# Second products one group further behind the first ones, four gate buffers, and tile 0 in another order

**Profiler page.** How to read it: one execution, slowest core, us unless ns; L and a number is a source line. 1 busy time by engine, 2 the same in 40 slices (tenths; PEclk the granted TensorE clock), 3 DMA queues, 4 the chain that set the end, 5 groups by cost and what they waited for, 6 DMA issues and landing times.

```text
span 1315.5 us, 19346 instructions
## 1 busy us (share of the span) xinstructions
PE 1308.1 (99%) x6973; PEld 1182.3 (90%) x6973; DVE 1189.6 (90%) x852; ACT 1250.6 (95%) x1074; POOL 1067.6 (81%) x690
## 2 busy tenths in 40 slices
PE   9999999999999999999999999999999999999999
PEld 6899999999999999999999999999999999999998
DVE  8998988988989989889999889898898898898887
ACT  5999999999999999999999999999999999999997
POOL 5998988888888888888888888888888888888423
PEclk9999999999999999999999999999999999999999
DMA  8446454455454464455554544644544545444333
GB/s 259 90 119 141 99 120 102 117 126 123 96 117 111 117 141 102 116 105 120 120 126 98 118 104 117 141 108 111 111 117 117 130 98 123 96 114 105 84 73 73
DMA packets 35711, 151.46 MB, mean 115 GB/s; under 512 B 3952, under 2 KB 10864, under 8 KB 35696
## 3 DMA queue, kind: packets, MB, share of 16 engines
q0 software_dynamic: 18288, 99.88, 38.5%
q1 hardware_dynamic: 16976, 51.27, 11.1%
q10 hardware_dynamic: 432, 0.12, 0.0%
HBM read 38.80 MB, written 12.58 MB: 39 GB/s over the span
## 4 chain that ended last, share of the span: by engine, by line
PE 96%; POOL 3%; DVE 1%; DMA 0%; issue 0%; ACT 0%; SPq 0%; POOLq 0%; DVEq 0%
PE ops L854 50%; PE hps L844 44%; PE hps L791 1%; POOL prod L357 1%; POOL conv_row L360 1%; PE hps L797 0%; POOL second_row L370 0%; DMA xwin<-in_x_windows 0%; PE ops L918 0%; PE ops L807 0%; DVE gate L717 0%; POOL conv_row L357 0%; POOL den L386 0%; PE ops L812 0%; DVE den L757 0%
## 5 line engine op out<-in xcount | busy, mean ns | idle before, releaser
L854 PE MATMUL ops<-wo,gate 128*128 128x192 f32 x4072 | 694.3, 326 | 2.4 <-DVE xt_hl L677 2.0
L854 PEld LDWEIGHTS ops<-wo,gate 128*128 128x128 f32 x4072 | 673.0, 190 | 19.6 <-DVE xt_hl L677 2.4
L744 DVE SCALAR_TENSOR_TENSOR num<-num,coef,hps 128x1536 f32<-128x1536 f32 (+1 forms) x192 | 313.1, 1631 | 101.4 <-ACT num L592 100.4
L717 DVE SCALAR_TENSOR_TENSOR gate<-num,coef,den 128x1536 f32<-128x1536 f32 x191 | 396.4, 2075 | 1.8 <-ACT den L555 0.7
L360 POOL TENSOR_TENSOR conv_row<-conv_row,prod 128x768 f32<-128x768 f32 x150 | 326.3, 2175 | 11.7
L357 POOL TENSOR_TENSOR prod<-xwin,taps 128x768 f32<-128x768 f32 x180 | 325.0, 1806 | 2.5
L750 DVE SCALAR_TENSOR_TENSOR num<-num,coef,hps 128x1536 f32<-128x1536 f32 (+1 forms) x192 | 314.3, 1637 | 6.8
L592 ACT ACTIVATE num<-hps,coef 128x1536 f32<-128x1536 f32 (+1 forms) x192 | 269.4, 1403 | 0.0
L552 ACT ACTIVATE den<-den 128x1536 f32<-128x1536 f32 x191 | 259.0, 1356 | 7.1 <-DMA den<-beta 6.5
L555 ACT ACTIVATE den<-den 128x1536 f32<-128x1536 f32 x191 | 257.3, 1347 | 5.2
L386 POOL DMA_DIRECT2D den<-beta x127 | 111.8, 881 | 162.5 <-ACT beta L582 157.2
(11 more groups left out here) (78 smaller groups left out, 845.2 us busy)
## 6 DMA issues: line engine op xcount, KB each, us to landing
den<-beta POOLq DMA_DIRECT2D x127, 768.0 KB, 5.8
xwin<-in_x_windows SPq DMA_DIRECT2D x32, 960.0 KB, 4.4
out<-out_sb SPq DMA_DIRECT2D x31, 384.0 KB, 5.9
taps_raw<-in_weight_gen SPq DMA_DIRECT2D x31, 112.0 KB, 5.6
wo<-in_w_out SPq DMA_DIRECT2D x1, 1536.0 KB, 12.7
gate<-in_w_in SPq DMA_DIRECT2D x2, 640.0 KB, 8.2
gate<-in_w_in SPq DMA_DIRECT2D x2, 384.0 KB, 9.6
out<-out_sb SPq DMA_DIRECT2D x2, 192.0 KB, 1.9
```

The costliest lines, as they stand in the source:

```text
L717: dve.scalar_tensor_tensor(slot(gate, g), slot(num, g), coef[:, 0:1], slot(den, g), ALU.add, ALU.mult).then_inc(gate_ready, 1)
L744: dve.scalar_tensor_tensor(slot(num, g), slot(num, g), coef[:, 2:3], h_of(q), ALU.add, ALU.mult).then_inc(num2_ready, 1)
L854: last = pe.matmul(ops[:, j // 2, (j % 2) * D:(j % 2 + 1) * D], gate[:, g % GATE_RING, n * COLS + j * P:n * COLS + (j + 1) * P], wo[:, c, ...
```

**Old kernel.**

- time, median of 3 runs: 1317.38 us (1317.38 to 1318.10)
- the profiled execution's own time: 1317.34 us
- its span in the profile: 1315.5 us
- busy: TensorE, VectorE, ScalarE, GpSimd: 1308.1, 1189.6, 1250.6, 1067.6 us
- TensorE waits listed over the whole span: 2.0, 1.5, 0.3, 0.3 and 0.3 us
- length of a tile by ScalarE's copies of the output (601.22 and 641.53 us): 40.31 us

**Reference program.**

```python
# x (4, 4096, 192), weight_gen (4, 4096, 8, 7): a causal convolution of 7 taps, with its own softmaxed taps per token and head
w = exp(weight_gen - max(weight_gen)); w = w / (sum(w) + 1e-9)
y[b, s, h, g] = sum over k of w[b, s, h, k] * x_pad[b, s + k, h, g]
# then a feed-forward layer with a rational activation, w_in (192, 2048), w_out (2048, 192)
h = y @ w_in
P = a[0] + a[1] * h + a[2] * h**2 + a[3] * h**3
Q = 1.0 + abs(b[0]) * abs(h) + abs(b[1]) * h**2
out = (P / (Q + 1e-6)) @ w_out
```

**Modification.** The lag of the second products goes from 3 to 4 groups, and the gate has four buffers instead of three. ScalarE's copy of a tile's output, which is put at group `LAG - 1`, moves from group 2 to group 3 with it. In tile 0, group 1 becomes a first product of five passes from split weights, which GpSimd splits before it makes the products for tile 1. Its denominator is added by DMA, where GpSimd and VectorE made it before. The transposes for tile 1 stand together ahead of group 2, and their splitting moves ahead of group 2 on ScalarE and VectorE. The last of the seven tap products for tile 1 shares a buffer with `conv_row`.

```diff
-LAG = 3
+LAG = 4
 RING = 4
-GATE_RING = 3
+GATE_RING = 4
...
-        second_row = sb("second_row", [P, TAPS * ROW])
-        second_prod = [second_row[:, k * ROW:(k + 1) * ROW] for k in range(TAPS)]
+        second_row = sb("second_row", [P, (TAPS - 1) * ROW])
+        second_prod = [second_row[:, k * ROW:(k + 1) * ROW] for k in range(TAPS - 1)] + [conv_row[:, :]]
...
+            def group_wi_lo(q):
+
+                units = slice(GROUP_START[q] * P, (GROUP_START[q] + GROUP_CHUNKS[q]) * P)
+                pool.tensor_tensor(wi_lo[:, :, units], wi_raw(0)[:, :, units], wi_hi[:, :, units].bitcast(F32),
+                                   ALU.subtract).then_inc(first_wi_lo_ready, 1)
...
+            pool.wait_ge(wi_hi_ready, 1)
+            group_wi_lo(1)
             pool.wait_ge(pre_taps, 2)
...
             def group(t, odd, q, first):
 
+                if first and q == 1:
+                    pool.wait_ge(square_ready, 2)
+                    pool.sem_inc(pool_passed, 1)
+                    pool.dma_start(slot(den, 1), slot(beta, 1), accum_op=ALU.add).then_inc(first_q1_by_dma, 16)
+                    return
...
             def first_wi_lo_piece():
 
-                units = PIECE_UNITS[0]
-                pool.wait_ge(wi_hi_ready, 1)
-                pool.wait_ge(h_ready, len(PIECE_GROUPS[0]))
-                pool.tensor_tensor(wi_lo[:, :, units], wi_raw(0), wi_hi[:, :, units].bitcast(F32),
-                                   ALU.subtract).then_inc(first_wi_lo_ready, 1)
+                pool.wait_ge(h_ready, 1)
+                group_wi_lo(0)
...
                 for q in range(GROUPS):
                     i = GROUPS * t + q
                     g = place(odd, q)
+                    if first and q == 2:
+                        hi_part0(1, 1, ops[:, 0, :])
+                        first_hi_part1(1, 1, ops[:, 1, :])
                     if not first or q >= INVERT_LAG:
...
-                    if first and q == 2:
-                        hi_part0(1, 1, ops[:, 0, :])
-                        first_hi_part1(1, 1, ops[:, 1, :])
...
-            def second_denominator():
-
-                wait_beta(dve, 0, 1)
-                dve.tensor_tensor(slot(den, 1), slot(den, 1), slot(beta, 1), ALU.mult).then_inc(q_by_dve, 1)
...
-                    if first and q == 2:
-                        second_denominator()
-                        lo_part0(1, ops[:, 0, :], 3)
-                        first_lo_part1(1, ops[:, 1, :], 4)
...
                     if first and q == 1:
+                        lo_part0(1, ops[:, 0, :], 3)
+                        first_lo_part1(1, ops[:, 1, :], 4)
                         wi_lo_piece(3)
...
             def first_tile():
 
                 raw_product(0)
-                raw_product(1)
                 pe.wait_ge(xt_lo_ready, 2)
-                adding_transposes(second_prod, second_products, range(4))
+                pe.wait_ge(first_wi_lo_ready, 1)
+                first_product(1, 0)
+                adding_transposes(second_prod, second_products)
                 for q in range(2, GROUPS):
                     pe.wait_ge(h_used, q - 1)
                     first_product(q, 0, True)
-                    if q == 2:
-                        adding_transposes(second_prod, second_products, range(4, TAPS))
                     if q == LAG:
                         pe.wait_ge(xt_lo_ready, 4)
                         pe.wait_ge(wo_loaded, 16)
                     if q >= LAG:
                         back(0, 0, q, True)
-                pe.wait_ge(first_wi_lo_ready, 1)
+                pe.wait_ge(first_wi_lo_ready, 2)
```

More of the change, by code:

```diff
@@ L39 @@
 GATE_LAG = 2
-LAG = 3
+LAG = 4
 RING = 4
-GATE_RING = 3
+GATE_RING = 4
 BETA_RING = 3
-POOL_GROUPS = ()
 DMA_GROUPS = (0, 2, 3, 5)
@@ L206, in conv_rational_ffn @@
         square_ready = sem("square_ready")
+        first_q1_by_dma = sem("first_q1_by_dma")
         q_by_dma = [sem(f"q_by_dma{n}") for n in range(len(DMA_GROUPS))]
@@ L215, in conv_rational_ffn @@
         q_by_dve = sem("q_by_dve")
-        q_by_pool = sem("q_by_pool")
         ln_ready = sem("ln_ready")
@@ L243, in by_dma @@
                 return False
+            if isinstance(t, int) and (t, q) == (0, 1):
+                return True
             return q in DMA_GROUPS
@@ L250, in wait_q @@
                 return
+            if isinstance(t, int) and (t, q) == (0, 1):
+                engine.wait_ge(first_q1_by_dma, 16)
+                return
             if q in DMA_GROUPS:
@@ L254, in wait_q @@
                 return
[L255 to L258, removed]
+            per_tile = GROUPS - len(DMA_GROUPS)
+            engine.wait_ge(q_by_dve, per_tile * t + sum(n not in DMA_GROUPS for n in range(q + 1)) - 1)
         def wait_beta(engine, t, q):
             per_tile = GROUPS - len(DMA_GROUPS)
-            engine.wait_ge(beta_by_pool, per_tile * t + sum(n not in DMA_GROUPS for n in range(q + 1)))
+            engine.wait_ge(beta_by_pool, per_tile * t + sum(n not in DMA_GROUPS for n in range(q + 1)) - 1)
         EVACUATE_AT = LAG - 1
@@ L383, in group @@
                     g = place(odd, q)
-                    pool.wait_ge(square_ready, len(DMA_GROUPS) * t + n + 1)
+                    pool.wait_ge(square_ready, len(DMA_GROUPS) * t + n + (1 if first and q == 0 else 2))
                     pool.sem_inc(pool_passed, 1)
@@ L448, in tile @@
                             pool.wait_ge(x_loaded[odd], after_dmas(t + 2, odd))
-                            pool.wait_ge(xt_ps1, t + 1)
-                            pool.wait_ge(xt_ps0, t + 1)
+                            pool.wait_ge(xt_ps1, 2 if first else t + 1)
+                            pool.wait_ge(xt_ps0, 2 if first else t + 1)
                         for n in (FIRST_STEPS_OF if first else STEPS_OF)[q]:
@@ L735, in tile @@
                     if first and q == 4:
-                        dve.wait_ge(first_wi_lo_ready, 1)
+                        dve.wait_ge(first_wi_lo_ready, 2)
                     if not first or q >= GATE_LAG:
                         gate_of(i - GATE_LAG, place(odd, q, GATE_LAG), not first or q - GATE_LAG >= GATE_RING)
-                    if first and q == 2:
-                        second_denominator()
-                        lo_part0(1, ops[:, 0, :], 3)
-                        first_lo_part1(1, ops[:, 1, :], 4)
                     dve.wait_ge(lin_ready, i + 1)
@@ L752, in tile @@
                     if first and q == 1:
+                        lo_part0(1, ops[:, 0, :], 3)
+                        first_lo_part1(1, ops[:, 1, :], 4)
                         wi_lo_piece(3)
-                    elif q not in POOL_GROUPS + DMA_GROUPS:
+                    elif q not in DMA_GROUPS:
                         wait_beta(dve, t, q)
```

**Predicted.** TensorE was taken to bound the kernel, so only tiles 0 and 1 counted: the second first product of tile 1 starts 1.2 us later, perhaps with a second low-clock stretch, giving 1318.8 us, range 1315.6 to 1323.0 us.

**Effect.** The edit hardly moved the run time (+0.2%).

| | before | changed |
|---|---|---|
| time, median of 18 runs | 1317.36 us (1317.11 to 1318.82) | 1319.63 us (1319.38 to 1321.45) |
| ratio, 95% interval | | 1.002 (1.0014 to 1.0026) |
| profiled execution, its span | 1317.34 us, 1315.5 us | 1321.31 us, 1319.5 us |
| busy: TensorE, VectorE, ScalarE, GpSimd | 1308.1, 1189.6, 1250.6, 1067.6 us | 1307.6, 1192.9, 1251.0, 1056.5 us |

The changed kernel is 2.3 us slower, by the medians. Its 18 runs fall into two groups: twelve between 1319.38 and 1319.81 us, and six between 1320.98 and 1321.45 us.

What follows compares the result with a forecast made beforehand.

Steps and rivals of the forecast that it cites:

- No gain in the steady part: Steady stretch: TensorE is busy for all of 400 us at full clock, so a larger lag gives it nothing.
- ScalarE's later copy: Steady stretch: ScalarE, busy 387 of 400 us, copies output one group later, still done before TensorE asks for it.
- The gap in tile 0: Tile 0, group 4's first product: TensorE comes at about 36 us, waits for VectorE until 41, idles 5 us.
- this low clock: Tile 0, behind the 5 us gap: clock falls to 0.51, costing TensorE about 1.7 us again, as before.
- The term that was mis-sized: Tile 1, second first product: release at about 63.6 us plus 3.8 us owed; 67.4 against 66.2, 1.2 us later.
- The saving of the raw product: Tile 0, group 1: five passes of 2.3 us replace the raw product's 4.2 us, 1.9 us less.
- The second stretch at low clock: Tile 1, second first product: perhaps another stretch at low clock beside the 1.2 us delay; no size given.
- The other side: VectorE releases group 2 by 39.5 us, clock stays up, no tile 1 wait: 1314 us; faster by over 0.2%: 0.14.

**Why the prediction was right.**

The forecast was 1318.8 us with a range of 1315.6 to 1323.0 us; 1319.63 us were measured.

**The main cause.** The larger lag costs 3.4 to 3.8 us, once. With the lag alone the kernel took 1320.96 us against 1317.53; with everything but the lag it took 1316.03 us against 1319.63 for the whole change, which is 3.6 us, or 3.8 if each is taken against the kernel before that ran beside it. In the first two tiles TensorE runs ahead of the other engines and waits for them. With lag 4 and the new order its last wait is for the release of a PSUM half at 64.4 us, for the second first product of tile 1. With lag 3 and the new order it is for the gate of group 3 at 60.66 us, and the second product of group 3 fills the time up to that release. Both then start the next work at 64.7 us, with four second products done at lag 3 and three at lag 4, and TensorE is busy from there to its last product. The fourth takes 3.77 us, and at lag 4 it is done behind that moment. The reordering of tile 0 gives 1.2 to 1.5 us back. The net is 2.3 us slower.

**No gain in the steady part.** It was said that TensorE has no wait there that a larger lag could take away, and that ScalarE's later copy would still be in time. Both held: from 120 to 1260 us TensorE is busy throughout in both kernels, with 6085 recorded matmuls before and 6084 after.

**The gap in tile 0.** It was forecast that group 4's first product would wait for VectorE until 41 us, 5 us of idling, with a low clock behind it. It waited 4.9 us, until 41.3, and the clock fell to 0.50. The forecast also listed this low clock as a cost of about 1.7 us but did not add it to the sum, which was right: with the second product of group 0 put into that gap the kernel took 1319.56 us, no less, because the wait moved one group on. Time lost ahead of a later wait was given back by that wait.

**The term that was mis-sized.** The release in tile 1 was put at about 63.6 us and came at 64.4 us. The forecast added the second product that is then still undone, 3.8 us: 67.4 against 66.2 us, 1.2 us slower. The same sum with the measured start of the transposes is 64.67 + 3.77 = 68.44 against 66.16, 2.28 us slower, and the medians differ by 2.27 us. That they agree to 0.01 us is luck: with lag 4 and the new order this start lies between 64.48 and 64.87 us in three profiles. The forecast took the release to move with VectorE's own work, by 2.1 us. It moved by 1.25 us, because it hangs on GpSimd: in both kernels VectorE waits 1.9 us for GpSimd's part of group 4's denominator, and that came 1.24 us earlier (53.75 against 54.99 us). Behind it VectorE needs 2.6 us to multiply and 2.7 us for the gate of group 3 before it gets to the two passes that release the half. In the changed kernel GpSimd works from 28.3 us up to that part with no idle time listed, so what it has to do in tile 0 sets the release. The forecast did not name this wait.

**The saving of the raw product.** It was put at 1.9 us (4.2 us for the float32 product of group 1, 2.3 us for the five passes) and measured 1.8 us: 20.57 to 24.78 us before, 20.81 to 23.25 after. But it lies ahead of the last wait and so did not count as such; the forecast's sum left it out too. What the new order gains is what it moves the end of that wait: with lag 3 from 62.16 to 60.66 us, for the gate of group 3, and with lag 4 the start of the work behind it from 66.07 to 64.67 us.

**The second stretch at low clock** was named as a "perhaps". It came in the profiled run (granted clock 0.69 from 65 to 70 us, ten passes in 3.85 instead of 2.44 us), and it is the likely reason of the runs near 1321 us: with small matmuls in that gap none of ten runs exceeded 1320.5 us. No profile of a run in the lower group was taken, so this stays an inference. It does not make the median. The Trainium skill, on the page "TensorE: Matmul & The Clock Gate" in Part 1, says that how many matmuls run at the low clock at its start differs between runs of one kernel. Behind a gap the traces here agree: after the same gap of 4.9 us, in two kernels that are the same up to there, ten passes took 3.72 and 4.39 us.

**The other side.** The way to 1314 us needed a release at 39.5 us, a clock that stays up and no wait in tile 1. The release came at 41.3, the clock fell, and TensorE waited 2.0 us in tile 1 for the other release.

**What to carry to other kernels.**

When a kernel is bound by one engine from some moment on, its time is that moment plus what the engine has still to do. Look for the last wait on another engine while the pipeline fills, and count the work done ahead of it: a larger lag takes work out of the fill, where the engine idles anyway, and puts it behind, where it is not free. A gap ahead of that last wait can cost nothing, however large it looks in the list of waits: filling one of 4.9 us changed nothing here, and the fastest kernel, at 1316.0 us, has 2.6 us of gaps ahead of its last wait, more than the kernel before. To move the last wait itself, follow it back to the engine that sets it: here the wait is for VectorE, which waits for GpSimd. A larger lag should pay where the steady part shows waits that it can take away; no run here has such a part.

**What the runs showed of the hardware.**

TensorE's clock was at its lower level, 1.2 instead of 2.4 GHz, when TensorE took up work after gaps of 2.0 us (0.51 in the kernel before, 0.69 over five us in the changed kernel's profile), 3.6, 4.9 and 5.7 us, and stayed at 1.00 in the profiles after gaps of 1.1, 1.2 and 1.5 us. Ten passes of the first product that began at the low clock took 3.7 to 4.4 us instead of 2.4 us, and after the same gap of 4.9 us they took 3.72 us in one profile and 4.39 us in another. The changed kernel, with its gap of 2.0 us in tile 1, has times in two groups 1.7 us apart; the kernel with the lag set back to 3, whose longest gap there is 1.2 us, has two of ten runs 1.5 us above the other eight. There is no profile of these two, but their mean granted clock is 0.999, where the other eight have 1.000.
